# Gate logits of a dense layer: token blocks as column groups, and one transpose instead of a fold

## The edit

The gate's products no longer give each 128-channel chunk a column group of the array. Each block of 128 tokens gets one, and the four channel chunks are accumulated into the bank. What comes out is 96 x 128 instead of 128 x 384, it is copied, and one transpose takes the place of the fold. The gate stands in front of the transposed rows, VectorE copies its result before the rows, the transpose stands inside the third hidden block instead of the fold inside the fourth, and the logits are copied one step of VectorE earlier. The matrix `fold` and its setup are gone.

```diff
-        fold = sb("fold", [P, E], f32)
-        parts = sb("parts", [P, TT], f32)
+        parts = sb("parts", [SUB * QUAD, P], f32)
...
+        turned = ps_x[DC - 1][:, P:P + SUB * QUAD]
...
             def rows_transposed(t):
-                pe.wait_ge(s_xTc, DC * (t + 1))
...
-            def gate_chunk(c):
-                last = nc.tensor.matmul(ps_x[DC - 1][QUAD * c:QUAD * (c + 1), 0:TT], wide[:, c, :], xT[:, c, :],
-                                        start=True, stop=True)
+            def gate_chunk(bank, c):
+                for m in range(SUB):
+                    last = nc.tensor.matmul(bank[QUAD * m:QUAD * (m + 1), 0:P], wide[:, c, :], xT[:, c, m * P:(m + 1) * P],
+                                            start=c == 0, stop=c == DC - 1)
                 if c == DC - 1:
                     last.then_inc(s_gated, 1)
...
-            def fold_logits(m):
-                last = nc.tensor.matmul(ps_x[DC - 1][:, m * E:(m + 1) * E], parts[:, m * P:(m + 1) * P], fold[:],
-                                        start=True, stop=True)
...
+            def turn_logits(t):
+                pe.wait_ge(s_parts, t + 1)
+                nc.tensor.transpose(turned, parts[:], identf[0:SUB * QUAD, 0:SUB * QUAD]).then_inc(s_log, 1)
 
             def last_logits(t):
 
                 for c in range(DC):
                     pe.wait_ge(s_xTc, DC * t + c + 1)
-                    last = nc.tensor.matmul(ps_h[0][QUAD * c:QUAD * (c + 1), 0:TT], wide[:, c, :], xT[:, c, :],
-                                            start=True, stop=True)
-                last.then_inc(s_gated, 1)
-                for m in range(SUB):
-                    pe.wait_ge(s_parts, t + m + 1)
-                    fold_logits(m)
+                    gate_chunk(ps_h[0], c)
+                turn_logits(t)
...
                         hidden(i + s, 1 - s, 1, t * FC + FC + 1)
+                        pe.wait_ge(s_xTc, DC * (t + 1))
+                        gate(t)
                         rows_transposed(t)
-                        gate(t)
-                        hidden(i + s, 1 - s, 2, t * FC + FC + 2)
-                        hidden(i + s, 1 - s, 3, t * FC + FC + 3, between=lambda m: folded(t, m))
+                        hidden(i + s, 1 - s, 2, t * FC + FC + 2, between=lambda m: turn_logits(t) if m == 2 else None)
+                        hidden(i + s, 1 - s, 3, t * FC + FC + 3)
...
             def copy_parts(t):
                 dve.wait_ge(s_gated, t + 1)
-                nc.vector.tensor_copy(parts[:], ps_x[DC - 1][:, 0:TT]).then_inc(s_parts, 1)
+                nc.vector.tensor_copy(parts[:], ps_x[DC - 1][0:SUB * QUAD, 0:P]).then_inc(s_parts, 1)
...
-                nc.vector.tensor_copy(logits[:, bass.ds(t * SUB, SUB), :].rearrange("p a e -> p (a e)"),
-                                      ps_x[DC - 1][:, 0:SUB * E]).then_inc(s_logc, 1)
+                nc.vector.tensor_copy(logits[:, bass.ds(t * SUB, SUB), :],
+                                      turned.rearrange("p (m n) -> p m n", m=SUB)[:, :, 0:E]).then_inc(s_logc, 1)
 
             def last_parts():
                 dve.wait_ge(s_gated, TILES)
-                for m in range(SUB):
-                    cols = slice(m * P, (m + 1) * P)
-                    nc.vector.tensor_copy(parts[:, cols], ps_h[0][:, cols]).then_inc(s_parts, 1)
+                nc.vector.tensor_copy(parts[:], ps_h[0][0:SUB * QUAD, 0:P]).then_inc(s_parts, 1)
...
-                    if f == FC - 1:
-                        copy_logits(t)
                     step(t * FC + f + LAG, (f + LAG) % FC,
-                         meanwhile=(lambda: (copy_rows(t), copy_parts(t))) if f == FC - 3 else lambda: None,
+                         meanwhile={FC - 3: lambda: (copy_parts(t), copy_rows(t)),
+                                    FC - 2: lambda: copy_logits(t)}.get(f, lambda: None),
...
-            nc.vector.tensor_tensor(fold[:], identf[:, 0:E], identf[:, QUAD:QUAD + E], ALU.add).then_inc(s_wide, 1)
-            dve.wait_ge(s_wide, 2)
+            dve.wait_ge(s_wide, 1)
             nc.vector.tensor_copy(wide[:, :, 0:E], wg[:]).then_inc(s_wide, 1)
-            for first in (2 * QUAD, 3 * QUAD):
-                nc.vector.tensor_tensor(fold[:], fold[:], identf[:, first:first + E], ALU.add).then_inc(s_wide, 1)
-                dve.wait_ge(s_wide, 2 + first // QUAD)
```

More of the change, by code:

```diff
@@ L710, in gate @@
                 for c in range(DC):
-                    gate_chunk(c)
-            def fold_logits(m):
-                last = nc.tensor.matmul(ps_x[DC - 1][:, m * E:(m + 1) * E], parts[:, m * P:(m + 1) * P], fold[:],
-                                        start=True, stop=True)
[L716 to L723, removed]
+                    gate_chunk(ps_x[DC - 1], c)
+            def turn_logits(t):
+                pe.wait_ge(s_parts, t + 1)
+                nc.tensor.transpose(turned, parts[:], identf[0:SUB * QUAD, 0:SUB * QUAD]).then_inc(s_log, 1)
             def last_logits(t):
@@ L1581 @@
 WCH = 8
-N_WIDE = 5
+N_WIDE = 2
 N_TABLES = 9 + 5 + 4 + 3 + 1
```

## The computation

```python
def _moe_ref(x, w_in, w_out):
    h = x @ w_in                      # 2304 x 512 @ 512 x 2048
    g = h * np.cos(h)
    return g @ w_out                  # 2304 x 512

def _moe2_ref(x, w_gate, w1, w2):
    cap = N // E                      # 2304 / 8
    logits = x @ w_gate               # 2304 x 8
    order = np.argsort(-logits.flatten())
    # tokens are given to experts in this order, at most cap each
    ...
    for e in range(E):
        mask = assigned == e
        out[mask] = np.maximum(x[mask] @ w1[e], 0.0) @ w2[e]
    return out
```

## Where the time went without the edit

| | |
|---|---|
| time, median of 3 runs | 841.3 us (840.88 to 843.73) |
| the profiled execution | 841.67 us, span 839.9 us |
| PE busy | 792.2 us (94%) |
| DVE busy | 587.8 us (70%) |
| ACT busy | 456.7 us (54%) |
| PE waits before L687 | 1.8 us in all, 1.2 us of it for the copy of the logits (L814) |
| mean granted TensorE clock | 0.983 of full speed |

### Profiler output for the unedited kernel

How to read it: one execution, slowest core, us unless ns; L and a number is a source line. 1 busy time by engine, 2 the same in 40 slices (tenths; PEclk the granted TensorE clock), 3 DMA queues, 4 the chain that set the end, 5 groups by cost and what they waited for, 6 DMA issues and landing times. The chain is left out here.

```text
span 839.9 us, 17463 instructions
## 1 busy us (share of the span) xinstructions
PE 792.2 (94%) x6468; PEld 752.3 (90%) x6468; DVE 587.8 (70%) x1486; ACT 456.7 (54%) x1066; POOL 210.2 (25%) x258
## 2 busy tenths in 40 slices
PE   7888899999999999999999999877999999999995
PEld 6666689999999999999999999766999999989995
DVE  5999959768776786776877667577887786763111
ACT  6999967556555555555655555213255354364451
POOL 6561202412331251241233111010111211211211
PEclk9999999999999999999999999968999999999998
DMA  7988724556566456745656543148697797897960
GB/s 238 305 274 249 240 68 151 176 188 237 201 206 217 172 187 218 234 169 189 237 202 200 181 159 121 44 167 287 222 379 272 253 373 246 294 332 238 347 229 28
DMA packets 73870, 183.29 MB, mean 218 GB/s; under 512 B 7056, under 2 KB 26000, under 8 KB 73792
## 3 DMA queue, kind: packets, MB, share of 16 engines
q1 hardware_dynamic: 49648, 96.19, 32.6%
q0 software_dynamic: 24000, 85.73, 30.5%
q10 hardware_dynamic: 144, 0.31, 0.1%
HBM read 134.50 MB, written 47.71 MB: 217 GB/s over the span
## 5 line engine op out<-in xcount | busy, mean ns | idle before, releaser
L872 ACT ACTIVATE d_angle<-d_angle 128x384 f32<-128x384 f32 x96 | 50.4, 525 | 160.4 <-DVE d_angle L780 160.4
L687 PE MATMUL d_x<-d_gh,k_w_hi 128*128 128x384 f32 x384 | 129.6, 338 | 1.8 <-DVE k_logits L814 1.2
L688 PE MATMUL d_x<-d_gl,k_w_hi 128*128 128x384 f32 x384 | 129.1, 336 | 0.0
L689 PE MATMUL d_x<-d_gh,k_w_lo 128*128 128x384 f32 x384 | 129.1, 336 | 0.0
L622 POOL DMA_DIRECT2D w_low<-k_raw x64 | 36.4, 569 | 254.9 <-DVE k_raw L830 254.9
L776 DVE TENSOR_SCALAR d_turns<-d_h 128x384 int32<-128x384 f32 x96 | 53.2, 554 | 66.8 <-PE d_h L668 66.8
L790 DVE TENSOR_TENSOR d_gl<-d_angle,d_gh 128x384 fp32r<-128x384 f32 x96 | 68.6, 714 | 31.9 <-ACT d_gh L881 28.2
L668 PE MATMUL d_h<-k_xh,k_w_hi 128*128 128x384 f32 x384 | 82.7, 337 | 0.5 <-PEq L141 0.5
L668 PE MATMUL d_h<-k_xh,k_w_lo 128*128 128x384 f32 x384 | 82.6, 337 | 0.0
L1542 ACT ACTIVATE k_w_hi<-k_raw 128x1024 fp32r<-128x1024 f32 x64 | 67.5, 1054 | 27.4 <-DMA k_raw<-in_w 27.4
L668 PE MATMUL d_h<-k_xl,k_w_hi 128*128 128x384 f32 x384 | 82.2, 336 | 0.0
(11 more groups left out here) (219 smaller groups left out, 1805.6 us busy)
## 6 DMA issues: line engine op xcount, KB each, us to landing
k_raw<-in_w POOLq DMA_DIRECT2D x64, 512.0 KB, 5.0
w_low<-k_raw POOLq DMA_DIRECT2D x64, 512.0 KB, 3.1
k_raw<-in_w SPq DMA_DIRECT2D x64, 512.0 KB, 6.3
k_w_lo<-w_low SPq DMA_DIRECT2D x64, 512.0 KB, 7.7
a_v<-in_vW SPq DMA_DIRECT2D x16, 384.0 KB, 6.3
x<-k_plain SPq DMA_DIRECT2D x16, 288.0 KB, 5.5
a_k<-in_kT SPq DMA_DIRECT2D x15, 304.0 KB, 5.3
k_raw<-in_w_in POOLq DMA_DIRECT2D x8, 512.0 KB, 6.4
```

What stands on the lines that cost most here:

```text
L687: nc.tensor.matmul(out, wh[1][:, w], gh[f % GR][:], start=f == 0, stop=False)
L688: nc.tensor.matmul(out, wh[1][:, w], gl[f % GR][:], start=False, stop=False)
L689: last = nc.tensor.matmul(out, wl[1][:, w], gh[f % GR][:], start=False, stop=f == FC - 1)
L872: nc.scalar.activation(angle[i][:], angle[i][:], ACT.Abs).then_inc(s_abs, 1)
```

## Forecast, written ahead of the run

TensorE was taken to bound the kernel where the change acts. Per boundary +0.35 gate, -0.45 fold, -0.24 wait: net -0.35 us, about -1.7 over five; last tile about -0.9; together -2.6, giving 838.7 us, range 836.3 to 841.8.

## Measured

Run time stayed within half a per cent, down by 0.49%.

The changed kernel takes 838.3 us (median of 5 runs, 836.71 to 839.11) against 841.3 us before (5 runs, 840.39 to 843.73). The ratio is 0.9951, 95% interval 0.9934 to 0.9967: 0.5% faster. Timed again later it took 837.68 us against 842.64 us, ratio 0.9940 (0.9917 to 0.9962).

A forecast was written before the change was run, and what follows sets the result against it.

The forecast's parts named there:

- The wait for the logits: Before the fourth bank's first product at each tile boundary: the 0.24 us TensorE wait goes, as logits are copied earlier.
- Gate and rows: At each tile boundary: the gate's products, 24 instructions over three column groups, take about 1.15 us, 0.35 more than 0.78.
- The fold: At each tile boundary: six fold instructions costing 0.58 us give way to one transpose of 0.12, so 0.45 us goes.
- The last tile: Chain directly before the routing: products -0.35 us, fold from 0.83 to some 0.3 us (-0.5), so about -0.9 us arrives.
- The way to a slower kernel: Gate: if 0.097 us per instruction is a floor, 2.3 us, each boundary 0.8 us longer, end near 844.5 us; slower: 0.10.

## Looking back

### Why the prediction was right

**The main cause.** TensorE bounds the dense layer, and the change takes 0.89 us out of each of five tile boundaries and 0.94 us out of the chain behind the last tile: the period from gate to gate falls from 70.03 to 69.14 us, and the routing starts 406.5 us behind the first product into the banks instead of 411.9. That is 5.4 us. The largest part, 0.51 us a boundary and 2.5 us in all, is a wait: the next tile's first product into the fourth bank stood until VectorE had copied the logits out of it. Shown alone: with nothing but that copy moved one step earlier the period was 69.52 us and the kernel 0.38% faster (0.9962, interval 0.9948 to 0.9977). The new products, with at most 0.03 us from the other moves, bring the other 0.38 us of a period (69.52 to 69.14), 1.9 us in all, and the last chain 0.94 us.

**The time.** 838.7 us was forecast, 838.3 measured, with a loss of 2.6 us forecast and 3.0 between the medians. That they are so close is luck. In the profile the gain in front of the routing was 5.4 us and not 2.6; 1.2 us of it were given back later, and a late start of the dense layer took another 1.3 us, neither of them forecast. The late start did not come back when the changed kernel was timed again: then it was 5.0 us or 0.60% faster by the medians (4.2 us between the profiled executions), against 0.49% at first. The forecast of 2.6 us is 0.31%, just outside both intervals (0.33 to 0.66% and 0.38 to 0.83%). The mechanism held in every term in front of the routing; the size of the whole was put too low.

**The wait for the logits: right in kind, half its size.** The prediction took 0.24 us a boundary from the idle time that the row of the waiting product shows, and let it go with the earlier copy. The starts tell more: 264.61, 265.19, 265.48 us for products that otherwise follow each other by 0.17 us. That is 0.52 us. The row begins to count idle time only when the product before it is shown as ended, 0.34 us after its start, and the product after a wait also takes longer to be followed by its neighbour (0.29 us instead of 0.17). The Trainium skill (Perfetto Trace Analysis, Tensor Engine Instruction (MATMUL, LD_WEIGHTS)) says that TensorE's end times are estimated by the profiler and not observed. This trace is in keeping with that, as products shown 0.34 us long start 0.17 us apart, but no run here has an observed end to hold against it.

**Gate and rows: +0.35 us forecast, +0.20 measured.** The prediction scaled the gate's time by 4/3, as three column groups share the columns of four, and added a little for small pieces. The gate's 24 instructions take 1.01 us instead of the 0.78 us of eight, where 4/3 alone gives 1.04, so the scaling was good and the allowance was not needed. The hidden products now in front of the gate take 0.10 us longer, and the rows, which stood there before, 0.13 us less (1.28 instead of 1.41).

**The fold: -0.45 us forecast, -0.58 measured.** The transpose was priced at 0.12 us and the fold at its own 0.58. The 24 hidden products around them took 4.94 us with the fold and 4.36 with the transpose. The group behind each belongs to the price, since it takes longer than the usual 0.69 us: fold and group took 1.37 us (261.17 to 262.54), so 0.68 for the fold, transpose and group 0.79 (260.35 to 261.14), so 0.10 for the transpose.

**The last tile: -0.9 us forecast, -0.94 measured.** The prediction took 0.35 us off the products and 0.5 off the fold. The chunks' products to the copy of their result fell from 1.53 to 1.13 us, the copy, fold and copy from 1.21 to 0.68. With only the last tile's chain in the new form the routing started 0.9 us earlier; the time of that kernel (0.9989, interval 0.9977 to 1.0002) can't tell that from nothing.

**The way to a slower kernel** that the prediction named was a floor of 0.1 us for each 4-byte product, which would have made the gate 2.3 us long. It took 1.01 us for 24 instructions, 0.04 each, so there is no such floor here.

**What was left out: the experts.** The prediction put nothing there. From the routing's first operation to the end the kernel took 304.5 us before and 305.7 and 305.8 in two profiles of the changed one. In both TensorE waits once, 1.5 and 1.2 us, for the gather of an expert's rows, and starts on them 70.2 and 70.1 us behind the routing's start instead of 69.2; before, it found the rows loaded. The slowest of this gather's three parts took 4.8 and 4.5 us from issue to landing, the fastest 3.0; before, TensorE started on the rows 3.3 us after the last issue (601.3 to 604.6) without a wait. Why it lands later is open: no run changed that stretch. Nor does an earlier routing alone explain the loss: with nothing but the copy of the logits moved the routing started at 532.83 us and nothing was given back (304.5), with the old products in all the new places it started at 532.79 and 1.1 us was (305.6), without a wait at this gather. The granted clock, which falls and rises at other points of this stretch in every profile, is a rival that no run rules out.

### What to carry to other kernels

On a saturated TensorE, read a wait's cost from the distance of the starts on both sides of it, not from its idle time: 0.24 us of idle was 0.52 us of start distance. Before rebuilding products to free a bank earlier, move the copy that frees it: one line brought 0.38% of the change's 0.5 to 0.6%. And follow a gain in front of a stage with loads into that stage: here 1.2 to 1.3 of 5.4 us were given back there, and a kernel whose routing started 2.6 us earlier gave back nothing.

### What the runs showed of the hardware

In front of products on 32 columns, full-width products take 0.10 to 0.12 us longer to the next start. Four hidden products take 0.79 us there instead of 0.69 (with the old gate as with the new one), and twelve transposed rows 1.41 instead of 1.29. The Trainium skill (TensorEngine Tiling (Array Packing), Key Properties) says that changing the tiling mode drains TensorE. The 0.10 us in front of the gate agree with that, but no run here separates the drain from other causes. The side behind does not tell: four hidden products take 0.80 us behind the old gate (258.29 to 259.09), but also 0.79 behind the full-width fold (261.75 to 262.54).
